# Masks on GpSimd, first steps by tiles, a fused slot maximum and halved last outputs in an attention, soft-MoE and squared-ReLU kernel

**Trace summary.** How to read it: one execution, slowest core, us unless ns; L and a number is a source line. 1 busy time by engine, 2 the same in 40 slices (tenths; PEclk the granted TensorE clock), 3 DMA queues, 4 the chain that set the end, 5 groups by cost and what they waited for, 6 DMA issues and landing times.

```text
span 498.3 us, 12899 instructions
## 1 busy us (share of the span) xinstructions
PE 482.6 (97%) x4629; PEld 402.4 (81%) x4629; DVE 363.1 (73%) x1026; ACT 346.8 (70%) x765; POOL 95.0 (19%) x223
## 2 busy tenths in 40 slices
PE   8999999999999998999998999999999999999996
PEld 6667776776676642337898999999999999999996
DVE  6787877787787571339989977867787786778782
ACT  2888897897888710009999887777777767777740
POOL 1555545545455404400000000000000000000000
PEclk9999999999999999999999999999999999999999
DMA  7799889885565789994010101011010101101011
GB/s 286 276 349 375 338 308 354 318 295 183 185 198 197 295 325 403 410 409 183 1 45 0 43 2 43 0 42 38 4 42 0 42 0 42 42 0 42 0 43 44
DMA packets 17980, 77.26 MB, mean 155 GB/s; under 512 B 2320, under 2 KB 2320, under 8 KB 14352
## 3 DMA queue, kind: packets, MB, share of 16 engines
q1 hardware_dynamic: 14720, 60.95, 32.9%
q10 hardware_dynamic: 3216, 15.73, 8.4%
HBM read 70.39 MB, written 6.29 MB: 154 GB/s over the span
## 4 chain that ended last, share of the span: by engine, by line
PE 78%; ACT 8%; DVE 7%; issue 3%; POOL 1%; DMA 1%; DVEq 0%; ACTq 0%; POOLq 0%
PE bank L1730 14%; PE bank L1731 14%; PE bank L1732 14%; ACT probs L1091 5%; PE bank L1383 5%; PE bank L1702 4%; PE bank L1371 4%; PE bank L1398 3%; PE bank L1661 3%; PE bank L1632 3%; PE bank L1403 2%; PE bank L1444 2%; PE bank L1423 2%; PE bank L1747 2%; PE bank L1748 1%
## 5 line engine op out<-in xcount | busy, mean ns | idle before, releaser
L1091 ACT ACTIVATE probs<-probs,nmax 128x232 f32<-128x232 f32 (+1 forms) x192 | 88.7, 464 | 29.5 <-DVE nmax L567 28.7
L1730 PE MATMUL bank<-t_hi,s_hi 128*128 128x256 f32 x352 | 98.8, 281 | 1.0 <-DVE s_lo L914 1.0
L479 POOL TENSOR_SCALAR probs<-probs,rden 128x232 f32<-128x232 f32 (+1 forms) x192 | 83.1, 452 | 87.0 <-DVE rden L576 87.0
L1731 PE MATMUL bank<-t_lo,s_hi 128*128 128x256 f32 x352 | 98.7, 280 | 0.0
L1732 PE MATMUL bank<-t_hi,s_lo 128*128 128x256 f32 x352 | 98.5, 280 | 0.0
L1222 ACT ACTIVATE g_s<-bank 128x1024 f32<-128x1024 f32 x47 | 48.0, 1023 | 29.9 <-PE bank L1702 29.9
L1271 ACT ACTIVATE s_hi<-s 128x512 fp32r<-128x512 f32 x88 | 55.1, 627 | 17.9 <-DVE s L1021 13.8
L1730 PEld LDWEIGHTS bank<-t_hi,s_hi 128*128 128x128 f32 x352 | 66.5, 189 | 1.2 <-DVE s_lo L914 1.2
L1731 PEld LDWEIGHTS bank<-t_lo,s_hi 128*128 128x128 f32 x352 | 66.4, 189 | 0.0
L1732 PEld LDWEIGHTS bank<-t_hi,s_lo 128*128 128x128 f32 x352 | 66.4, 189 | 0.0
L914 DVE TENSOR_TENSOR s_lo<-s,s_hi 128x512 fp32r<-128x512 f32 x88 | 57.1, 687 | 6.8 <-DVE s L1021 3.3
(11 more groups left out here) (211 smaller groups left out, 1035.7 us busy)
## 6 DMA issues: line engine op xcount, KB each, us to landing
qkv_s<-qkv_dram SPq DMA_DIRECT2D x15, 1028.0 KB, 7.1
qkv_s<-qkv_dram SPq DMA_DIRECT2D x16, 704.0 KB, 5.2
w_s<-w_dram ACTq DMA_DIRECT2D x5, 2048.0 KB, 11.2
w_s<-w_dram SPq DMA_DIRECT2D x13, 512.0 KB, 8.7
out_dram<-o_stage SPq DMA_DIRECT2D x24, 256.0 KB, 2.0
wo_raw<-w_out_dram SPq DMA_DIRECT2D x4, 1024.0 KB, 17.8
win<-w_in_dram SPq DMA_DIRECT2D x3, 1024.0 KB, 11.3
w_a<-w_dram SPq DMA_DIRECT2D x5, 512.0 KB, 6.2
```

The costliest lines, as they stand in the source:

```text
L479: last = pool.tensor_scalar(probs[:, v % 2, m, a, 0:w], probs[:, v % 2, m, a, 0:w], rden[:, v % 2, m, a:a + 1], 1.0, ALU.mult, ALU.mult)
L1091: act.activation(probs[:, v % 2, m, a, 0:w], probs[:, v % 2, m, a, 0:w], ACT.Exp, bias=nmax[:, v % 2, m, a:a + 1], scale=-1.0, accum_out=d ...
L1730: pe.matmul(OUT[n], hi, W_HI[n](at_f), start=(c == 0 and f == 0 and n in (0, 2, 4, 5)), stop=False, skip_group_check=True)
L1731: pe.matmul(OUT[n], hi, W_LO[n](at_f), start=False, stop=False, skip_group_check=True)
```

**Starting point.**

- time, median of 3 runs: 501.52 us (501.33 to 501.64)
- profiled execution, its own time: 500.05 us
- its span: 498.3 us
- TensorE matmul busy: 482.6 us (97%)
- VectorE busy: 363.1 us (73%)
- ScalarE busy: 346.8 us (70%)
- GpSimd busy: 95.0 us (19%)
- granted TensorE clock: 1.00
- chain that ended last: PE 78%, ACT 8%, DVE 7%, issue 3%, POOL 1%, DMA 1%
- stores of `o_stage`: 24 of 256 KB, 2.0 us from issue to landing

**Reference program.**

```python
def attention(q, k, v, n_global, n_local):
    scores = q @ k.T / sqrt(D)
    rel = pos[:, None] - pos[None, :]
    is_global, is_local = pos[None, :] < n_global, (rel >= 0) & (rel < n_local)
    dist = where(is_global & ~is_local, n_local, abs(rel))
    scores = where(is_global | is_local, scores - slopes * dist, -1e9)
    a = exp(scores - max(scores)); a /= a.sum(-1) + 1e-9
    return a @ v
def moe(x, phi, w1, w2):
    logits = x @ phi                                   # 3072 x 32 slots
    d = exp(logits - logits.max(0)); d /= d.sum(0) + 1e-9
    slot_input = (d.T @ x).reshape(8, 4, 512)
    slot_out[e] = relu(slot_input[e] @ w1[e]) @ w2[e]
    c = exp(logits - logits.max(1)); c /= c.sum(1) + 1e-9
    return c @ slot_out
def last(x, w_in, w_out):
    return relu(x @ w_in) ** 2 @ w_out
```

**Change tried.**

- `dist` and `drop` for the tiles after the first are made on GpSimd as soon as the two counts are there, and VectorE waits for `far_masks`.
- Steps 0 and 1 of the first batch take reciprocals and normalise tile by tile; scores of step 2 are issued before the first transpositions, and the idle products in front of them go from 8 to 3.
- In the slot chain the last addition to `log_t` and its maximum are one instruction; `fold` is made earlier; `si_t` is made and copied by halves from two banks.
- In the last pair the seventh product goes to bank 0, its two sums run in another order, and the last two tiles are stored in four halves of 128 KB.

```diff
+                pool.wait_ge(counts_f, 1)
+                pool.tensor_scalar(drop[:, :], rel[:, :], n_f[:, 1, 0:1], MASKED / SCALE, ALU.is_ge, ALU.mult).then_inc(far_masks, 1)
+                pool.tensor_scalar(dist[:, :], rel[:, :], n_f[:, 1, 0:1], None, ALU.min).then_inc(far_masks, 1)
+                pool.wait_ge(far_masks, 1)
+                pool.tensor_scalar(drop[:, FAR:FAR + GLOB], col[:, 0:GLOB], n_f[:, 0, 0:1], MASKED / SCALE, ALU.is_ge, ALU.mult)\
+                    .then_inc(far_masks, 1)
...
-                for s in range(STEPS):
+                for s in range(2):
+                    normalise(0, s, (0,))
+                    normalise(0, s, (1,))
+                for s in range(2, STEPS):
                     normalise(0, s)
...
+                def recips_of(v, m):
+                    dve.wait_ge(exped, 4 * v + 2 * m + 2)
+                    done = (recip_first, recip_done)[m]
+                    dve.tensor_scalar(den[:, v, m, :], den[:, v, m, :], 1e-9, None, ALU.add).then_inc(done, 1)
+                    dve.wait_ge(done, 2 * v + 1)
+                    dve.reciprocal(rden[:, v, m, :], den[:, v, m, :]).then_inc(done, 1)
...
                 bias_scores(0, 0, (0,))
-                own(dve.tensor_scalar(drop[:, at_g], col[:, 0:GLOB], ng, masked, ALU.is_ge, ALU.mult))
-                own(dve.scalar_tensor_tensor(drop[:, :], rel[:, :], nl, drop[:, :], ALU.is_ge, ALU.mult))
-                own(dve.tensor_scalar(dist[:, :], rel[:, :], nl, None, ALU.min))
+                dve.wait_ge(far_masks, 3)
                 for h in range(2):
                     make_bias(h)
                 dve.wait_ge(masks_ready, 4)
                 bias_scores(0, 0, (1,))
-                recips(0, 0)
-                for s in range(1, STEPS):
+                recips_of(0, 0)
+                bias_scores(0, 1, (0,))
+                recips_of(0, 1)
+                bias_scores(0, 1, (1,))
+                recips_of(1, 0)
+                make_bias0(2)
+                make_bias(2)
+                recips_of(1, 1)
+                for s in range(2, STEPS):
...
-                mark(add_share(LAST, PAIRS - 1, bank[4][:, 0:2 * P]), "log_t")
+                mark(dve.tensor_tensor_reduce(out=log_t[SG, :], in0=bank[4][SG, 0:2 * P], in1=log_t[SG, :], scale=1.0, scalar=-3.0e38,
+                                              op0=ALU.add, op1=ALU.max, accum_out=bat_max), "log_t")
...
-            pe("si_t")
-            mark(dve.tensor_copy(si_t[:, :, :], bank[2][:, 0:P].rearrange("p (c s) -> p c s", c=DC)), "si_t")
+            for n in range(2):
+                pe(("si_t_0", "si_t")[n])
+                mark(dve.tensor_copy(si_t[:, 2 * n:2 * n + 2, :], bank[(2, 7)[n]][:, 0:P // 2].rearrange("p (c s) -> p c s", c=2)),
+                     ("si_t_0", "si_t")[n])
...
+            def last_outputs(k, o):
+                dve.wait_ge(product_done, k * 14 + 13)
+                need(k, 5)
+                dve.tensor_tensor(o_stage[:, 2 * o, HD:D], bank[7][:, 0:HD], post[:, 1, :], ALU.add).then_inc(o_made, 1)
+                dve.wait_ge(product_done, k * 14 + 14)
+                dve.tensor_tensor(o_stage[:, 2 * o + 1, 0:HD], post[:, 2, :], bank[0][:, 0:HD], ALU.subtract).then_inc(o_made, 1)
...
-                if s < STEPS:
+                if s < STEPS and (s != 2 or prev):
                     scores(b, s)
                 if s < 2 and not prev:
-                    idle_start((1, 8)[s])
+                    idle_start((1, 3)[s])
+                if s == 1 and not prev:
+                    scores(b, 2)
...
+            store_half(0, 0, 1)
+            store_half(1, 1, 4)
+            store_half(0, 1, 6)
+            store_half(1, 0, 7)
```

More of the change, by code:

```diff
@@ L228, in build @@
         far_iota = sem("far_iota")
+        counts_f = sem("counts_f")
+        far_masks = sem("far_masks")
+        recip_first = sem("recip_first")
         iotas_all = sem("iotas_all")
@@ L296, in build @@
         out_v = out.rearrange("(t p) n -> t p n", p=P)
-        PE_M = ["share", "nat"] * windowed + ["log_back", "max_t", "disp_back", "max_b", "slots_0", "den", "slots_1", "si_t",
+        PE_M = ["share", "nat"] * windowed + ["log_back", "max_t", "disp_back", "max_b", "slots_0", "den", "slots_1", "si_t_0", "si_t",
                 "l1_0_0", "l1_0_1", "l1_0_2", "l1_0", "ht_0", "l2_0", "parts_0", "st_0",
@@ L303, in build @@
         ACT_M = ["x_nat"] * windowed + ["weight", "relu_0", "relu_1", "mix_gh_0", "mix_gh_1"]
-        DVE_M = ["log_t"] * windowed + ["max_row", "disp", "neg_diff", "w_sum", "slot_acc_0", "fold_n", "slot_acc_1", "si_t", "comb_rec",
+        DVE_M = ["log_t"] * windowed + ["max_row", "disp", "neg_diff", "w_sum", "slot_acc_0", "fold_n", "slot_acc_1", "si_t_0", "si_t", "comb_rec",
                  "relu_0", "h_t_0", "so_0", "comb_t_0", "so_t_0",
@@ L439, in store, with store_half @@
                 sp.dma_start(out_v[it * 4 + q], o_stage[:, q, :]).then_inc(out_in[q], 16)
-            with sp.Fori(0, NT // 4) as it:
+            def store_half(t, h, made):
+                sp.wait_ge(o_made, (NPAIR - 1) * 7 + made)
+                sp.dma_start(out_v[NT - 2 + t][:, h * HD:(h + 1) * HD], o_stage[:, 2 + t, h * HD:(h + 1) * HD]).then_inc(out_in[2 + t], 16)
+            with sp.Fori(0, NT // 4 - 1) as it:
                 for q in range(4):
                     store(it, q)
+            for q in range(2):
+                store(NT // 4 - 1, q)
+            store_half(0, 0, 1)
+            store_half(1, 1, 4)
+            store_half(0, 1, 6)
+            store_half(1, 0, 7)
             for q in range(4):
-                sp.wait_ge(out_in[q], 16 * (NT // 4 + 1))
+                sp.wait_ge(out_in[q], 16 * (NT // 4 + 1 + q // 2))
         @block.gpsimd
@@ L472, in _, with normalise @@
             if windowed:
-                def normalise(b, v):
-                    pool.wait_ge(recip_done, b * UNITS + (2 * v + 2))
+                pool.wait_ge(counts_f, 1)
[4 more added lines that the diff above has]
+                    .then_inc(far_masks, 1)
+                def normalise(b, v, tiles=(0, 1)):
+                    if tiles == (0,):
+                        pool.wait_ge(recip_first, 2 * v + 2)
+                    else:
+                        pool.wait_ge(recip_done, b * UNITS + (2 * v + 2))
                     pool.sem_inc(pool_waits, 1)
-                    for m in range(2):
+                    for m in tiles:
                         w = k_cols((2 * v + m) % TILES)[1]
@@ L525, in _ @@
             if windowed:
-                own(dve.memset(drop[:, :], masked))
                 dve.wait_ge(far_iota, 1)
@@ L535, in _ @@
             dve.wait_ge(consts_in, 16)
-            own(dve.tensor_copy(n_f[:, :, :], n_i[:, :, :]))
+            own(dve.tensor_copy(n_f[:, :, :], n_i[:, :, :]), counts_f, 1)
             ng, nl = n_f[:, 0, 0:1], n_f[:, 1, 0:1]
@@ L633, in slot_maxima @@
                     dve.sem_inc(waits_over, 1)
-                dve.tensor_reduce(bat_max, log_t[SG, :], axis=AX.X, op=ALU.max).then_inc(maxed, 1)
+                    dve.tensor_reduce(bat_max, log_t[SG, :], axis=AX.X, op=ALU.max).then_inc(maxed, 1)
                 dve.wait_ge(maxed, b * 4 + 1)
@@ L683, in _ @@
                         step(b, s, True)
-                for s in range(STEPS, STEPS + 2):
-                    step(LAST, s, True)
+                step(LAST, STEPS, True)
+                dve.wait_ge(iotas, 6)
+                own(dve.tensor_reduce(fold[:, :], ident[:, :].rearrange("p (g s) -> p s g", g=4), axis=AX.X, op=ALU.add))
+                step(LAST, STEPS + 1, True)
             else:
@@ L766, in _ @@
                 dve.wait_ge(small_copied, LAST * (PAIRS + 2) + PAIRS - 1)
-                mark(add_share(LAST, PAIRS - 1, bank[4][:, 0:2 * P]), "log_t")
+                mark(dve.tensor_tensor_reduce(out=log_t[SG, :], in0=bank[4][SG, 0:2 * P], in1=log_t[SG, :], scale=1.0, scalar=-3.0e38,
+                                              op0=ALU.add, op1=ALU.max, accum_out=bat_max), "log_t")
                 dve.wait_ge(mid_dve, dve_at["log_t"])
+                dve.sem_inc(maxed, 1)
             slot_maxima(LAST, windowed)
-            dve.wait_ge(iotas, 6)
-            own(dve.tensor_reduce(fold[:, :], ident[:, :].rearrange("p (g s) -> p s g", g=4), axis=AX.X, op=ALU.add), S2)
+            if not windowed:
+                dve.wait_ge(iotas, 6)
+                own(dve.tensor_reduce(fold[:, :], ident[:, :].rearrange("p (g s) -> p s g", g=4), axis=AX.X, op=ALU.add), S2)
             own(dve.tensor_copy(fold3[:, :, :], fold[:, :].unsqueeze(1).broadcast_to([P, GRP, SLOTS])), S2)
@@ L1078, in _ @@
             u_3_out_22(*end)
-            out_12(*end[:2])
-            out_21(*end[:2])
+            last_outputs(*end[:2])
         @block.scalar
@@ L1596, in _ @@
             mark(last, "slots_1")
-            spare(1)
             dve("fold_n")
@@ L1601, in _ @@
                 if c == DC // 2:
+                    mark(last, "si_t_0")
```

(19 more changed lines are left out.)

**Estimate beforehand.** TensorE was taken as nearly always busy (97% of the span) between three chains of waits, so time won there should reach the end: 2.0 + 0.8 + 0.7 = 3.5 us, less 0.2, gives 498.2 us, between 496.9 and 499.9.

**Effect.** New time over old: 0.9934, so faster.

| | before | after |
|---|---|---|
| time, median of 6 runs | 501.44 us (500.97 to 501.88) | 497.71 us (497.25 to 498.33) |
| ratio | 1 | 0.9934, 95% interval 0.9918 to 0.995 |
| profiled execution, its own time | 500.05 us | 497.44 us |
| its span | 498.3 us | 495.7 us |
| TensorE matmul busy | 482.6 us | 479.1 us |

The kernel is faster by 3.7 us. The two profiled executions lie only 2.6 us apart.

A forecast was written before the change was run, and what follows sets the result against it.

The forecast's parts named there:

- The start brings 2 us: First three steps: masks on GpSimd, work by tiles and earlier third-step scores bring the third step's bias and exponentials 2 us earlier.
- The masks: At the start, between the second tile's first scores and biases: moving VectorE's mask work to GpSimd takes 1.1 us off the chain.
- The lead should stay: Steps 2 to 7 of attention: paced by VectorE and ScalarE as before, so the 2 us won at the start should remain.
- a slow early TensorE: Early steps: thinner TensorE work could prolong the slow pace, costing 5 us against 3.5, giving 503 us; chance of slower 0.03.
- The slot chain brings 0.8 us: Slot chain: maximum joined to the addition, fold off the chain, si_t copy hidden by halves; about 0.8 us.
- The loads take back 0.2 us: Expert weights loading through the slot chain at about 400 GB/s could swallow part of the gain; 0.2 us subtracted.
- The end brings 0.7 us: Last outputs: one 0.41 us sum fewer, a 128 KB last store with one issue behind the sums; about 0.7 us.

**Why the prediction was right, and where it missed.**

The change was forecast at 498.2 us and came out at 497.7. The side and the size were right, and so was the start as the largest part. That the sum came so close is in part luck. Too little was taken off it for what is lost on the way, by 0.6 us in attention and 0.6 at the loads; against that, the end brought 0.4 us more than forecast, and about 1 us came from the clock, which was not in the sum at all.

**Main cause: the start.** With the masks on GpSimd, the first two steps by tiles and the third step's scores ahead of the first transpositions, and nothing else changed, the kernel took 498.66 us against 501.20 (ratio 0.9952, 0.9937 to 0.9967). That is 2.5 of the 3.7 us. About 1.5 of it is the lead that its trace shows (1.47 us at the last stage's first product), the rest is that fewer executions meet the slow clock told of below. Among executions with a mean granted clock above 0.997 the medians are 498.6 us and 500.3, 1.7 apart.

- *The start brings 2 us.* At the third step it did: its first bias moved from 15.34 to 13.28 us. The masks gave less of it than forecast, 0.73 us and not 1.1, because GpSimd took 2.5 us for them. The second step's first bias came 1.69 us earlier; the rest of that is put down to working by tiles, which was not tried apart.
- *The lead should stay.* It did not quite. It was 2.05 us through the first batch, 1.8 through most of the second and the third, and 1.50 at the last step of attention. It shrinks in two places, by about 0.25 us early in the second batch and by 0.36 us at the third step of the last. The 0.25 is not the lead's: all seven other traces show it against this one execution of the kernel before, those whose start is unchanged too. The 0.36 is. At 134.5 us, VectorE's next operation starts 0.56 us after its reciprocal where it was 0.20, though the scores it needs were done at 134.45. The loss is at the same step in all four traces with the changed start and in none of the other three with the old one. What makes it was not settled.
- *A term that was missing: the clock.* The prediction named a slow early TensorE as the danger for the changed kernel, at a price of 5 us. It was the kernel before that suffered more often, and the price was smaller. Where its early products ran fast, its idle products ended at 10.2 us, TensorE stood for 2.3, and the granted clock then fell to 0.50 (1.2 GHz) from about 14 to 17 us, which made the third step 1.1 us late. The mean granted clock of an execution tells of it: the three traced executions with 0.997 or less have the stretch, the five above do not. Of the kernel before 23 of 33 executions had 0.997 or less, with a median of 501.9 us against 500.3 for the others. Of the four kernels with the changed start 5 of 20 had. With five more idle products in the kernel before, and nothing else, none of 11 runs had it, and the time fell from 501.17 to 500.48 us (ratio 0.998, 0.9963 to 0.9997). The profiled execution of before was one without it, so a sum made from its rows alone could not hold this term of about 0.7 us. The Trainium skill, TensorE: Matmul & The Clock Gate, Part 1, says that the gate follows how busy TensorE has been of late and that one kernel meets it at different points from run to run. The traces agree: the same eight products took 1.92 us in one execution and 1.05 in another.
- *The slot chain brings 0.8 us.* From the last addition to the first expert product it was 0.94 us shorter, so the mechanism and nearly the size were right. Whether it reached the end is open. In the trace with this part alone 0.8 us were still there at the last stage's first product. But the times show no gain: alone it gave a ratio of 0.9996 (0.998 to 1.0012), and taking it out of the whole change left 497.61 us against 497.71.
- *The loads take back 0.2 us.* This is the term that failed, sized without a row for it. They took back 0.78 us: the lead of 2.38 us at the first expert product was 1.61 at the last stage's first, with 0.43 lost to a wait for expert weights at 214.8 us and 0.34 to waits for two blocks of `w_out`, the second until 225.32. With 2 MB less to load the same stretch was 0.78 us shorter again. The forecast went by a load rate of about 400 GB/s through the slot chain (it was 361 GB/s there, from 175.7 to 182.5 us, and 407 to 415 from 190 to 220). It should have asked how long before its first use each of those transfers landed.
- *The end brings 0.7 us.* It brought 1.14 us in the traces and 1.5 in the runs (ratio 0.9963, 0.9944 to 0.9982). One sum fewer is 0.34 us of that. The other 0.8 us is the store, for which the forecast left half as much. Its issue starts 0.02 us after the last sum ends, where it was 0.44, since no other issue stands in front of it: 0.42 us. From that issue to the end of the span it is 2.18 us in place of 2.57, with 128 KB in place of 256: 0.39 us.

Traces: 2.05 us won at the start, less 0.6 us in attention, plus 0.94 in the slot chain, less 0.78 to the loads, less 0.14 in the last stage, plus 1.14 at the end is 2.6 us, the difference of the spans. The medians differ by 1.1 us more, and most of that is the clock's: among executions with a mean granted clock above 0.997 the medians are 500.3 us before (10 executions) and 497.4 after (4), 2.9 apart. By their medians the three parts alone add up to 4.5 us (2.5, 0.5 and 1.5) where the whole gave 3.7; with intervals of about 0.8 us to either side of each, that difference shows nothing.

**What to carry to other kernels.**

A lead won ahead of a stretch that loads near the full rate is worth only what the loads' landing allows: read from the trace by how much each transfer beats its first user before adding gains in front of it. How much is lost does not follow from the lead alone: in three traces a lead of 2.38 us lost 0.78, one of 1.45 nothing, and one of 0.59 lost 0.67. Filler products (the idle ones here) that keep TensorE's clock up have to be counted for the fast pace as well as for the slow one, since a number that fills the gap in one execution leaves it open in the next. And when a profiled execution is quicker than the median of the timed ones, look at the mean clocks of the runs before taking rows from it: part of a change's gain may lie in executions that it doesn't show.

**What the runs showed of the hardware.**

- Two profiled executions of the same first instructions differed in when the early products got fast: eight 64x232 products took 1.92 us in one and 1.05 us in the other, at the same place in the kernel.
- After TensorE had 0.26 us of work between 10.0 and 12.6 us, the granted clock fell to 0.50 and stayed there until about 17 us although TensorE was busy all the while (3.00 of 3.00 us between 14 and 17). With 1.73 us of work in the same 2.6 us it stayed at 1.00. The work in these 2.6 us does not decide it alone: with 1.57 us it stayed at 1.00 in the whole change and fell to 0.50 in the change without the slot chain's part.
- GpSimd took 0.96 us for a minimum of 128x232 values against a scalar in each partition, where VectorE took 0.34 in before, and 1.24 us for a comparison and a product over the same shape. The Trainium skill, GPSIMD Engine Reference, section 4.1, puts operations with one input at roughly line rate on GpSimd. Here the minimum took 2.8 times VectorE's time, while VectorE worked beside it, and the measurement decides.
- VectorE's addition with a maximum in one instruction took 0.42 us for 96x256 values, plus 0.08 for the read of the result, where the plain addition of the same shape took 0.42 as well.
- A store of 128 KB took 1.7 us from issue to landing, one of 256 KB 2.0 to 2.1 us.
